# Relu's rows stored and fetched in ScalarE's own DMA queue, weights alone in SyncE's

### Which function is being tuned?

```python
for b in range(B):
    prev_e = -1
    for s in range(S):
        fresh_e = int(np.argmax(logits[b, s]))
        e = fresh_e if (s == 0 or local_gate[b, s] < 0.5) else prev_e
        prev_e = e
        ...
        h = np.maximum(x[b, s] @ w1[e], 0.0)      # w1[e]: 512 x 1024
        out[b, s] = p[e] * (h @ w2[e])            # w2[e]: 1024 x 512
```

### What does the change do?

`h_store` and `h_back` move from SyncE to ScalarE. ScalarE issues a tile's stores right behind its relu and the four fetches behind the high part of x. SyncE asks for weights alone: both halves of the next w1 as soon as tile t's relu has ended, both halves of the next w2 when the second product of the tile has read the old one and ScalarE has passed a new semaphore, `s_w2_seen`. Before, the second half of w1 was asked for behind the fetches, and the second half of w2 one tile later than the first.

```diff
-            def h_store(t, par):
-                for n in range(2):
-                    wait(sp, s_relu, 2 * t + n + 1)
-                    sp.dma_start(h_rows[par, :, n * 512:(n + 1) * 512],
-                                 h_act[:, n * 512:(n + 1) * 512]).then_inc(s_hw[n], 16)
-
-            def h_back(t, par):
-                wait(sp, s_ht, 2 * t)
-                for a in range(QUADS):
-                    wait(sp, s_hw[a // 2], 16 * (t + 1))
-                    sp.dma_start(h_part[32 * a:32 * a + 32, :]...,
-                                 h_rows[par]...[a]).then_inc(s_hp, 16)
...
-            def tile(t, par, w1=True, w2=True, rest=None):
+            def tile(t, par, w1=True, w2=True):
                 if w1:
-                    next_w1 = next_of(t + 1)
-                if w2:
-                    next_w2 = next_of(t - 1)
-                h_store(t, par)
+                    wait(sp, s_relu, 2 * t + 2)
+                    load_next_w1(t + 1, 1 - par)
...
-                if w1:
-                    load_next(load_w1, s_w1_in, 1 - par, *next_w1, 0, 1)
-                h_back(t, par)
-                if rest:
-                    load_half_w2(1, par, *rest)
-                if w1:
-                    load_next(load_w1, s_w1_in, 1 - par, *next_w1, 1, PIECES)
                 if w2:
                     wait(sp, s_y, t - 1)
-                    load_half_w2(0, 1 - par, *next_w2)
-                    return next_w2
+                    wait(sp, s_w2_seen, t - 1)
+                    load_next_w2(t - 1, 1 - par)
...
@@ ScalarE @@
+            def h_store(t, par):
+                for n in range(2):
+                    wait(act, s_relu, 2 * t + n + 1)
+                    act.dma_start(h_rows[par, :, n * 512:(n + 1) * 512],
+                                  h_act[:, n * 512:(n + 1) * 512]).then_inc(s_hw[n], 16)
+
+            def h_back(t, par):
+                wait(act, s_ht, 2 * t)
+                for a in range(QUADS):
+                    wait(act, s_hw[a // 2], 16 * (t + 1))
+                    act.dma_start(h_part[32 * a:32 * a + 32, :]...,
+                                  h_rows[par]...[a]).then_inc(s_hp, 16)
...
             relu(0, 0)
+            h_store(0, 0)
             x_hi(2, 0)
+            h_back(0, 0)
 
             act.wait_ge(s_tabs, 2)
             relu(1, 1)
+            h_store(1, 1)
             h_hi(0, 0)
             x_hi(3, 1)
+            h_back(1, 1)
...
                 relu(t, par)
+                h_store(t, par)
                 h_hi(t - 1, 1 - par)
                 if x:
                     x_hi(t + 2, par)
+                h_back(t, par)
 
                 if late:
                     half_next_w2(t - 3, 1, 1 - par, half - 1 + par)
+                act.sem_inc(s_w2_seen, 1)
                 if w:
                     split_next_hi(t, half + 1, s_w1_in[par], s_w1_hi, 0, W1C)
                 half_next_w2(t - 2, 0, par, half)
```

More of the change, by code:

```diff
@@ L313, in build @@
         s_w2_in = [[sem("s_w2_in00"), sem("s_w2_in01")], [sem("s_w2_in10"), sem("s_w2_in11")]]
+        s_w2_seen = sem("s_w2_seen")
         s_w2_hi, s_w2 = sem("s_w2_hi"), sem("s_w2")
@@ L487, in _, with load_next_w1, load_next_w2 @@
                 load_w2(1, PLACE, i, 0)
-            def load_half_w2(piece, par, e, at):
+            def load_next_w1(t, par):
+                e, at = next_of(t)
                 for place in (0, PLACE):
                     with sp.If(at == place):
-                        load_w2(e, place, piece, par)
-                if piece == 0:
-                    with sp.If(e == 0):
                         for i in range(PIECES):
-                            sp.sem_inc(s_w2_in[i][par], 16)
-            def load_next(load, s_in, par, e, at, first, last):
+                            load_w1(e, place, i, par)
+                with sp.If(e == 0):
+                    sp.sem_inc(s_w1_in[par], 16 * PIECES)
+            def load_next_w2(t, par):
+                e, at = next_of(t)
                 for place in (0, PLACE):
                     with sp.If(at == place):
[L503 to L507, removed]
-            def h_store(t, par):
-                for n in range(2):
-                    wait(sp, s_relu, 2 * t + n + 1)
-                    sp.dma_start(h_rows[par, :, n * 512:(n + 1) * 512],
-                                 h_act[:, n * 512:(n + 1) * 512]).then_inc(s_hw[n], 16)
-            def h_back(t, par):
-                wait(sp, s_ht, 2 * t)
-                for a in range(QUADS):
-                    wait(sp, s_hw[a // 2], 16 * (t + 1))
-                    sp.dma_start(h_part[32 * a:32 * a + 32, :].rearrange("p (s n) -> p s n", s=QUADS),
-                                 h_rows[par].rearrange("(s i) (a n) -> a i s n", s=QUADS, a=QUADS)[a]).then_inc(s_hp, 16)
+                        for i in range(PIECES):
+                            load_w2(e, place, i, par)
+                with sp.If(e == 0):
+                    for i in range(PIECES):
+                        sp.sem_inc(s_w2_in[i][par], 16)
             def next_of(t):
@@ L538, in tile @@
                                      weight_t[:, 64 * s:64 * s + QS]).then_inc(s_wrow, 16)
-                if w1:
-                    load_next(load_w1, s_w1_in, 1 - par, *next_w1, 0, 1)
-                h_back(t, par)
-                if rest:
-                    load_half_w2(1, par, *rest)
-                if w1:
-                    load_next(load_w1, s_w1_in, 1 - par, *next_w1, 1, PIECES)
                 if w2:
                     wait(sp, s_y, t - 1)
-                    load_half_w2(0, 1 - par, *next_w2)
-                    return next_w2
-            h_store(0, 0)
-            h_back(0, 0)
+                    wait(sp, s_w2_seen, t - 1)
+                    load_next_w2(t - 1, 1 - par)
             sp.wait_ge(s_tabs, 2)
-            e, at = next_of(1)
-            load_next(load_w1, s_w1_in, 1, e, at, 0, PIECES)
+            tile(0, 0, w2=False)
             tile(1, 1, w2=False)
-            rest = None
             for t in range(2, SURE):
-                rest = tile(t, t % 2, rest=rest)
+                tile(t, t % 2)
             used = sp.value_load(tab_end[0:1, E - 1:E], min_val=1, max_val=MT)
@@ L564, in _ @@
                 with sp.If(used > t):
[L565 to L568, removed]
+                    tile(t, t % 2, w1=(t < MT - 1))
         @block.gpsimd
@@ L966, in relu @@
                                          hidden[:, 2 * n:2 * n + 2], ACT.Relu).then_inc(s_relu, 1)
+            def h_store(t, par):
[7 more added lines that the diff above has]
+                    wait(act, s_hw[a // 2], 16 * (t + 1))
+                    act.dma_start(h_part[32 * a:32 * a + 32, :].rearrange("p (s n) -> p s n", s=QUADS),
+                                  h_rows[par].rearrange("(s i) (a n) -> a i s n", s=QUADS, a=QUADS)[a]).then_inc(s_hp, 16)
             def h_hi(t, par):
```

### Where does the old version spend its time?

How to read it: one execution, slowest core, us unless ns; L and a number is a source line. 1 busy time by engine, 2 the same in 40 slices (tenths; PEclk the granted TensorE clock), 3 DMA queues, 4 the chain that set the end, 5 groups by cost and what they waited for, 6 DMA issues and landing times.

```text
span 452.4 us, 13685 instructions
## 1 busy us (share of the span) xinstructions
PE 424.7 (94%) x3928; PEld 340.6 (75%) x3935; DVE 304.6 (67%) x502; ACT 227.7 (50%) x399; POOL 302.6 (67%) x324
## 2 busy tenths in 40 slices
PE   7999999999979988899999999999999969799992
PEld 3888888887868635688888888888888758588882
DVE  5678788887856677877845957375583938855450
ACT  3777778787767223354533644344544627524210
POOL 7877787876889205788876778487575755777111
PEclk9999999999999899999999999999999969999998
DMA  8999999999596683449699579779979898874330
GB/s 174 192 171 185 172 196 175 193 200 200 100 276 139 147 314 110 140 142 322 188 311 323 171 249 295 228 200 275 296 217 293 261 266 256 254 250 146 121 110 33
DMA packets 105740, 93.78 MB, mean 207 GB/s; under 512 B 49430, under 2 KB 84246, under 8 KB 105688
## 3 DMA queue, kind: packets, MB, share of 16 engines
q1 hardware_dynamic: 99960, 81.91, 69.6%
q0 software_dynamic: 5728, 11.30, 8.2%
HBM read 71.66 MB, written 22.82 MB: 209 GB/s over the span
## 4 chain that ended last, share of the span: by engine, by line
PE 72%; DMA 9%; DVE 6%; issue 5%; SPq 3%; ACT 2%; ACTq 1%; POOL 1%; DVEq 0%; POOLq 0%
PE psum L1692 41%; DMA h_rows<-tile_bufs 6%; PE psum L1416 5%; PE psum L1489 4%; PE psum L1504 3%; PE psum L1452 2%; PE psum L1398 2%; PE psum L1518 2%; PE psum L1582 2%; PE psum L1426 2%; DMA h_part<-h_rows 2%; PE psum L1475 2%; PE psum L1593 2%; PE psum L1465 2%; PE psum L1601 1%
## 5 line engine op out<-in xcount | busy, mean ns | idle before, releaser
L752 POOL DMA_INDIRECT tile_bufs<-x_rows,from_part x96 | 121.7, 1268 | 53.8 <-issue 27.6
L1692 PE MATMUL psum<-w_ring,h_t 128*128 x552 | 133.7, 400 | 7.1 <-DVE w_ring L1275 7.1
L1692 PE MATMUL psum<-w_ring,xg_t 128*128 x552 | 130.1, 391 | 1.5 <-DVE xg_t L1294 1.1
L1692 PEld LDWEIGHTS psum<-w_ring,h_t 128*128 128x128 f32 x552 | 106.1, 193 | 31.6 <-issue 8.2
L1692 PEld LDWEIGHTS psum<-w_ring,xg_t 128*128 128x128 f32 x552 | 103.4, 188 | 24.9 <-issue 2.9
L1275 DVE TENSOR_TENSOR w_ring<-w_ring (+1 forms) x28 | 63.4, 2291 | 28.0 <-ACT w_ring L930 17.1
L1301 DVE STREAM_TRANSPOSE h_raw<-h_part 128x512 f32<-128x512 f32 x46 | 29.9, 688 | 38.7 <-DMA h_part<-h_rows 38.7
L973 ACT CAST h_t<-h_raw 128x512 fp32r<-128x512 f32 x46 | 27.1, 622 | 55.5 <-DVE h_raw L1301 52.4
L965 ACT ACTIVATE tile_bufs<-psum 128x512 f32<-128x512 f32 x46 | 24.9, 594 | 58.3 <-PE psum L1692 58.3
L758 POOL DMA_INDIRECT out<-tile_bufs,to_row x23 | 30.9, 1342 | 29.6 <-DVE tile_bufs L1316 22.5
L930 ACT CAST w_ring<-w_ring (+1 forms) x14 | 26.6, 1908 | 16.1 <-issue 11.8
(11 more groups left out here) (186 smaller groups left out, 620.7 us busy)
## 6 DMA issues: line engine op xcount, KB each, us to landing
w_ring<-moe_w SPq DMA_DIRECT2D x28, 1024.0 KB, 9.0
h_rows<-tile_bufs SPq DMA_DIRECT2D x46, 256.0 KB
h_part<-h_rows SPq DMA_DIRECT2D x92, 128.0 KB
early<-q SPq DMA_DIRECT2D x32, 144.0 KB, 4.1
early<-k SPq DMA_DIRECT2D x32, 144.0 KB, 4.1
early<-v SPq DMA_DIRECT2D x16, 288.0 KB
x_rows<-early SPq DMA_DIRECT2D x48, 96.0 KB, 2.5
early<-v SPq DMA_DIRECT2D x32, 120.0 KB
```

Source lines behind the costliest of these rows:

```text
L752: pool.indirect_dma_start(xg[:, t % 2, s * 128:(s + 1) * 128], None, x_parts[:, :], bass.IndirectOffsetOnAxis(from_part[:, t, s:s + 1], 0) ...
L1692: ins = mm(bank[b][:, :], rows, w_ring[:, bass.ds(at + (off + c * width + n * 512), 512)], start=(c == 0 and k == 0), stop=(c == chunks - ...
```

### What were the times without the change?

| | |
|---|---|
| time, median of 3 runs | 449.63 us (449.22 to 449.74) |
| profiled execution, its span | 452.4 us |
| PE busy | 424.7 us (94%) |
| DVE busy / ACT busy / POOL busy | 304.6 / 227.7 / 302.6 us |
| products of the expert stage, `L1692`, 1104 matmuls | 133.7 + 130.1 us |
| h_rows<-tile_bufs (store), issues | 46 of 256 KB |
| h_part<-h_rows (fetch), issues | 92 of 128 KB |
| w_ring<-moe_w (weights), issues of 1 MB | 28, median 9.0 us to landing |
| PE idle before products, until DVE w_ring L1275 | 7.1 us in 2 waits |

### What was predicted before the run?

TensorE was taken to set the time in the expert stage; 0.6 + 0.2 - 3.5 = -2.7 us, of which 2.3 was taken, giving 447.3 us, in a range of 443.5 to 451.8 us.

### Did it help?

Run time went up by 8.9%.

| | before | after |
|---|---|---|
| time, median | 449.69 us (449.22 to 450.69) | 489.45 us (488.49 to 493.45) |
| ratio | | 1.089, 95% interval 1.084 to 1.094 |
| profiled execution, its span | 452.4 us | 487.0 us |

What follows compares the result with a forecast made beforehand.

Steps and rivals of the forecast that it cites:

- the two gaps that TensorE had: Expert stage, before the change: TensorE loses 4.40 and 2.75 us where a second product waits for VectorE's low parts of w2.
- the first tile: Start of the kernel: tile 0's fetch waits for the x cast's end at 190.41, costing 0.2 us more.
- the price of ScalarE's part: Costs in the sum from ScalarE's added issues and waiting: 0.6 us at the first gap, 0.2 us at the start.
- Transfers in a queue of their own: Fetches of relu's rows, moved out of the shared queue, should land some 5 us after issue, with weights loading beside them.
- ScalarE pays 2 to 3 us for issue and waiting: Second gap: the chain behind 372.23 moves some 5 us forward, but pays 2 to 3 us for issue and waiting.
- The first gap: TensorE's 4.40 us gap: the cast that ends it comes 0.6 us later, with the fetches before it.
- The second gap: TensorE's 2.75 us gap: most of it goes, and the slow product behind it too, 3.5 us less.
- The first fetch: Tile 0: fetched only after the x cast, transpose some 1.5 us later; TensorE's slack leaves 0.2 us more.
- The other side: ScalarE, blocked on the store's landing, ends both gaps' casts 2 us later, tile 0 costs 1 us more: 454 us; slower 0.30.
- A product behind a gap: Expert stage on TensorE: the products behind the two gaps take 7.83 and 7.36 us instead of 5.65.

### Why was the prediction wrong?

Forecast was 447.3 us, a little faster; measured were 489.45 us against 449.69 before. The sum was made of the two gaps that TensorE had, and of the first tile. The step that failed is the price of ScalarE's part: the sum put it at 0.6 + 0.2 us, and it took no account of gaps that did not exist yet. It measured 31 us.

**The main cause** is the place of the four fetches in ScalarE's program. ScalarE works in order. A fetch needs the store landed, so ScalarE stands before it, and behind it stand the casts of the weights, the next relu and the next high part of h, which all end in a product. With the weights paced as before the change, stores and fetches on ScalarE took 477.9 us; with the four fetches given back to SyncE and nothing else changed, 447.3 us. That is 31 us. Fetches in the same place that read a matrix of weights instead, and so wait for no store, took 465.0 us, so 13 us of it are the wait for the landing. (By the ratios, each to the kernel before measured beside it, 1.072, 0.988 and 1.035, it is 38 us in all and 17 for the wait.) Six issues of 32 bytes in each tile on ScalarE, added to the kernel before, cost 5 us. The remainder, some 13 us, was not taken apart, and its cause stays open: real fetches take longer to issue (1.77 against 1.11 us for four), and they are not issued before the cast of x begins, but no run prices either by itself.

**The second cause** is the weights in 2 MB at once. With SyncE storing and fetching as before the change, but asking for both halves of a matrix at once, the kernel took 465.8 us, 16 us more than the kernel before (19 by the ratio); on top of ScalarE's part it made 489.5 out of 477.9, 12 us. The two parts overlap: alone they cost 28 and 16 us, together 40.

Point by point:

- *Transfers in a queue of their own should land some 5 us after issue, as weights load beside them.* No row stood behind the 5 us. This step failed, and it carried the gain. Before the change, in the shared queue, the fetch issued from 361.92 to 364.11 us reached VectorE at 372.23, 8.1 us after its last issue. After it, in a queue of their own and with weights in flight, fetches needed 7.8 us (249.42 to 257.26) and 9.0 us (208.93 to 217.92), and with none in flight 3.1 us (188.86 to 191.96); the store near 240 us took up to 10.25. The Trainium skill, "DMA: Bandwidth & Descriptors", section "Issuing engines are not separate DMA queues", says that transfers started by different engines run on the same 16 DMA engines and interleave. The trace agrees as far as it shows this: from 249 to 255 us, with rows in one queue and weights in the other, all 16 engines were busy (share 1.03).
- *ScalarE pays 2 to 3 us for issue and waiting, and that matters in two tiles.* The size failed and so did the number of tiles. ScalarE stood idle up to 12.21 us before a cast, 60.7 us in all before the casts of w2 against 16.1 before the change. TensorE had no gap in the other tiles, but that is not the same as slack: the delay exceeded what slack there was, and six gaps of 1.02 to 4.58 us, 16.6 us together, opened in front of products of relu's rows, where none had been.
- *The first gap, 4.40 us, grows by 0.6 us.* It grew by 1.7, to 6.09 us, before a product of 8.03 us instead of 7.83. Two gaps in front of that, 4.95 and 1.37 us, are new ones that wait for w1.
- *The second gap mostly goes, with its slow product, 3.5 us less.* It did not: 2.75 us before, 2.80 after, its product 7.36 and 7.38 us. With the fetches back on SyncE the largest wait for w2 was 1.69 us, and the kernel was 1.2% faster than before the change.
- *The first fetch is issued when the cast of x is over, so the transpose comes 1.5 us later, and TensorE has nearly that much slack.* The fetch was issued from 187.07 on, when that cast began and not when it ended, and the transpose came 0.6 us later, counted from the first product (15.6 us behind it instead of 15.0). The second product of tile 0 followed without a gap. But that of tile 1 then waited 1.93 us for `h_t`, which I had not followed.
- *The other side: ScalarE, blocked on the landing, ends the casts of both gaps 2 us late, 454 us.* The mechanism was the right one, but it was priced at 4 us where the change cost 40, because it was applied to two tiles and not to all in which weights are loaded.
- *A product behind a gap takes some 2 us longer.* This term held in kind: seven of the eight products behind gaps of 1.8 us and more took 7.3 to 8.4 us instead of 5.66, and the mean granted clock behind the gap of 4.52 us was 0.66. The products' busy time grew by 11.3 us, a third of the loss.

My first explanation after the result fell as well. That the wait in front of the casts was the whole cause would have made the fetches harmless behind the casts; that kernel took 490.1 us, since they then met the weights and VectorE idled 88.0 us for them, against 29.8 us with the change.

### What carries over to other kernels?

Before a transfer that waits for another transfer is moved to a compute engine's queue, list what stands behind it in that engine's program and ask how long the landing takes in the worst stretch, not the median one: here the stores' median was 2.9 us and the worst stretch had 10.25. A dependent transfer is better left to an engine that has nothing else to do, here SyncE; one that depends only on the engine's own last result can be issued there at little cost, as the two stores showed (447.3 us with them on ScalarE). And slack must be counted for every tile: an engine that shows no gap may be a few us from one.

### What did the runs show of the hardware?

A queue of its own gave 512 KB of fetches no protection: 7.8 to 9.0 us from the end of the last issue to VectorE's start with 2 to 4 MB of weights in the other queue, 3.1 us with none, and 8.1 to 8.2 us behind weights in the same queue. ScalarE issued a fetch as the cast in front of it began, not when it ended (both at 187.07 us). Issues are short but not free: on ScalarE about 0.28 us each for 32 bytes and 0.44 us each for a 128 KB strip, and six small ones in each of 23 tiles added 5 us to a kernel in which ScalarE was busy only half the time.
